# A fused attention, routed-expert and dense-MLP kernel: the first pairs of heads in another order, and products of zeros in two waits of TensorE

## The edit

- SyncE loads q and k of pair 0 in two transfers; VectorE pools q when it is there, spreads the mask, and then pools k.
- GpSimd makes the mask first and the identity matrix behind it.
- GpSimd's first operations on values (the first of two additions that pool v) move ahead of the first normalization, and both normalizations of pair 0 move ahead of the subtraction of pair 1.
- TensorE transposes the local probabilities of pair 0 ahead of the pooled scores of pair 1, and multiplies the values of pair 0 ahead of the pooled scores of pair 2; VectorE takes those transposes right behind the band of pair 1.
- TensorE multiplies zeros 14 times at its start and 16 times behind the local scores of pair 1, into a bank that nothing reads.

```diff
+WARM = (14, 16)
...
-        load_qk(0, 0)
+        sp.dma_start(qk[0][:, 0:KAT], qk_in[0, :, 0:KAT]).then_inc(first_q_loaded, 16)
+        sp.dma_start(qk[0][:, KAT:], qk_in[0, :, KAT:]).then_inc(qk_loaded[0], 16)
         load_qk(1, 1)
...
-        pool.memset(ident[:], 0.0).then_inc(consts_ready, 1)
         pool.memset(mask[:, 1, :], 0.0).then_inc(consts_ready, 1)
-        pool.wait_ge(consts_ready, 2)
-        pool.affine_select(out=ident[:], in_=ident[:], compare_op=ALU.not_equal, fill=1.0, base=0,
-                           pattern=[[-1, P]], channel_multiplier=1).then_inc(consts_ready, 1)
-        pool.wait_ge(consts_ready, 3)
+        pool.wait_ge(consts_ready, 1)
...
+        pool.wait_ge(consts_ready, 9)
+        pool.memset(ident[:], 0.0).then_inc(consts_ready, 1)
+        pool.wait_ge(consts_ready, 10)
+        pool.affine_select(out=ident[:], in_=ident[:], compare_op=ALU.not_equal, fill=1.0, base=0,
+                           pattern=[[-1, P]], channel_multiplier=1).then_inc(consts_ready, 1)
         pool.wait_ge(consts_ready, 11)
...
         subtract_max(0, 0)
+        pool_v(0, 0, 0, 0)
         normalize_local(0, 0)
+        normalize_pooled(0, 0)
         subtract_max(1, 1)
-        normalize_pooled(0, 0)
-        for step in range(2):
-            pool_v(0, 0, 0, step)
+        pool_v(0, 0, 0, 1)
         pair(0, 0, 0, 2)
...
+        def pool_first(a):
+            dve.wait_ge((first_q_loaded, qk_loaded[0])[a], 16)
+            dve.tensor_reduce(qkd[0][:, a, 0:G], qk[0][:, KAT * a:KAT * a + S].rearrange("c (g r) -> c g r", r=FACTOR),
+                              AX, ALU.add).then_inc((first_q_pooled, pooled_qk)[a], 1)
...
-        pool_qk(0, 0, 0)
+        pool_first(0)
         spread_mask()
+        pool_first(1)
         band(0, 0)
...
         band(1, 1)
+        take_local(0)
         pooled_max(1, 1)
...
+        def warm(n):
+            nothing = prob[0][:, NB, :]
+            for _ in range(n):
+                pe.matmul(tr[1][0:WS, 0:WS], nothing, nothing, start=True, stop=True)
...
+        warm(WARM[0])
         local_scores(0, 0, 0)
         pooled_scores(0, 0)
         local_scores(1, 1, 0)
+        warm(WARM[1])
+        pe.wait_ge(consts_ready, 11)
+        turn_local(0, 0)
         pooled_scores(1, 1)
-        pe.wait_ge(consts_ready, 11)
-        pair(0, 0, 0, 2)
+        turn_pooled(0, 0)
+        local_scores(2, 0, 1)
+        local_values(0, 0, 0)
+        pooled_values(0, 0)
+        pooled_scores(2, 0)
         pe.wait_ge(wg_loaded, 16)
```

More of the change, by code:

```diff
@@ L262, in write_program @@
     clear_done = sem("clear_done")
+    first_q_loaded = sem("first_q_loaded")
+    first_q_pooled = sem("first_q_pooled")
     pooled_qk = sem("pooled_qk")
@@ L479, in _ @@
                                pattern=[[1, W]], channel_multiplier=-1).then_inc(consts_ready, 1)
-        pool.wait_ge(consts_ready, 7)
+        pool.wait_ge(consts_ready, 5)
         for quarter in range(4):
@@ L826, in spread_mask @@
         def spread_mask():
-            dve.wait_ge(consts_ready, 11)
+            dve.wait_ge(consts_ready, 9)
             middle = mask[:, 1:2, :]
@@ L900, in pair @@
                 local_reciprocals(m + 1, (i + 1) % 2)
-            take_local(m)
+            if not (isinstance(m, int) and m == 0):
+                take_local(m)
             if left == 0:
@@ L1140, in _ @@
         pe.wait_ge(clear_done, 8)
+        def warm(n):
+            nothing = prob[0][:, NB, :]
+            for _ in range(n):
+                pe.matmul(tr[1][0:WS, 0:WS], nothing, nothing, start=True, stop=True)
         def local_scores(m, par, k2):
             hold(pe, qk_loaded[par], 16 * (k2 + 1))
+            if isinstance(m, int) and m == 0:
+                pe.wait_ge(first_q_loaded, 16)
             if not (isinstance(m, int) and m < 2):
@@ L1155, in pooled_scores @@
             hold(pe, pooled_qk, m + 1)
-            if not (isinstance(m, int) and m == 0):
+            if isinstance(m, int) and m == 0:
+                pe.wait_ge(first_q_pooled, 1)
+            else:
                 hold(pe, pexp_done, PC * m)
```

## What the kernel has to compute

```python
def _attn_ref(q, k, v):                      # (4, 8, 576, 64)
    factor, scale = 4, 1.0 / np.sqrt(64)
    q_d, k_d, v_d = (a.reshape(4, 8, 144, 4, 64).mean(axis=3) for a in (q, k, v))
    out_up = np.repeat(sm_attn(q_d, k_d, v_d), factor, axis=2)      # softmax attention, pooled
    mask = np.abs(pos[:, None] - pos[None, :]) < factor             # local band
    scores = np.where(mask, scale * np.matmul(q, k.transpose(0, 1, 3, 2)), -1e9)
    attn = softmax(scores)
    return out_up + np.matmul(attn, v)

def _moe_ref(x, w_gate, w1, w2):             # x (2304, 512), 8 experts, hidden 1024
    logits = x @ w_gate
    expert_idx, gate_w = argmax(logits), softmax(logits)[argmax]
    # per token: gate_w * relu(x @ w1[e]) @ w2[e]

def _moe2_ref(x, w_in, w_out):               # hidden 2048
    h = x @ w_in
    g = np.where(h >= 1, h, np.where(h <= -1, 0.0, (h + 1) ** 2 / 4))
    return g @ w_out

def reference(**kwargs):
    x = _attn_ref(q, k, v).transpose(0, 2, 1, 3).reshape(2304, 512)
    return _moe2_ref(_moe_ref(x, ...), ...)
```

## The kernel as it stood

| | |
|---|---|
| median of 3 runs | 830.28 us (830.17 to 834.55) |
| the profiled execution | 828.18 us, span 826.3 us, mean granted clock 0.981 |
| PE (matmul) busy | 787.8 us, 95% |
| DVE / ACT / POOL busy | 387.4 / 276.0 / 418.7 us |
| chain that ended last | PE 82%, POOL 9%, issue 3%, DVE 3%, DMA 1%, ACT 1% |

### One profiled run, no edit

One profiled execution on the slowest core, in us unless ns is written; L12 is line 12 of the kernel. 1 busy time (PEld: TensorE's weight loads), 2 busy tenths in 40 slices (PEclk: granted clock), 3 DMA queues, 4 the chain that ended last, 5 costly groups with the idle time before them and its releaser, 6 DMA issues.

```text
span 826.3 us, 18797 instructions
## 1 busy us (share of the span) xinstructions
PE 787.8 (95%) x6410; PEld 681.8 (83%) x6411; DVE 387.4 (47%) x713; ACT 276.0 (33%) x581; POOL 418.7 (51%) x416
## 2 busy tenths in 40 slices
PE   6899984999999999999999999999999999999995
PEld 5677864778788888888799898999989889998984
DVE  7778968465554555554533332332433333242221
ACT  3556650223342233422243232232223224223221
POOL 6678872898786468864463232123214213223222
PEclk9999995999999999999999999999999999999999
DMA  8779952768664356743440010001002002000000
GB/s 252 227 227 271 273 156 61 241 221 211 205 196 149 127 166 205 214 152 116 128 129 1 1 54 24 0 14 65 1 0 77 0 0 77 0 0 39 1 1 38
DMA packets 49128, 89.24 MB, mean 108 GB/s; under 512 B 7040, under 2 KB 16384, under 8 KB 49088
## 3 DMA queue, kind: packets, MB, share of 16 engines
q10 hardware_dynamic: 23040, 41.95, 16.6%
q1 hardware_dynamic: 22608, 35.37, 13.9%
q0 software_dynamic: 3440, 11.38, 4.3%
HBM read 73.58 MB, written 15.10 MB: 107 GB/s over the span
## 4 chain that ended last, share of the span: by engine, by line
PE 82%; POOL 9%; issue 3%; DVE 3%; DMA 1%; ACT 1%; ACTq 0%; POOLq 0%; DVEq 0%; SPq 0%
PE tp L1301 11%; PE tp L1303 11%; PE tp L1302 11%; POOL wts L512 7%; PE pt L1303 5%; PE pt L1302 5%; PE pt L1301 5%; PE xo L1301 4%; PE xo L1303 3%; PE xo L1302 3%; PE sc L1302 3%; PE sc L1303 3%; PE sc L1301 3%; PE xo L1201 2%; POOL xg L585 2%
## 5 line engine op out<-in xcount | busy, mean ns | idle before, releaser
L620 POOL TENSOR_TENSOR act_s<-act_f,act_s 128x384 fp32r<-128x384 f32 x96 | 97.5, 1018 | 278.0 <-ACT act_s L807 277.8
L512 POOL TENSOR_TENSOR wts<-stage,wts 128x512 fp32r<-128x512 f32 x144 | 184.5, 1303 | 67.0 <-ACT wts L700 66.1
L700 ACT CAST wts<-stage 128x512 fp32r<-128x512 f32 x144 | 88.8, 621 | 196.8 <-DMA stage<-in_moe_w 86.7
L1301 PE MATMUL tp<-x2T,wts 128*128 128x384 f32 x384 | 130.7, 340 | 0.0
L1303 PE MATMUL tp<-x2T,wts 128*128 128x384 f32 x384 | 128.9, 336 | 0.0
L1302 PE MATMUL tp<-x2T,wts 128*128 128x384 f32 x384 | 128.7, 335 | 0.0
L805 ACT ACTIVATE clamped<-clamped,mhalf 128x384 f32<-128x384 f32 x96 | 59.2, 617 | 199.1 <-DVE clamped L1112 199.1
L1112 DVE TENSOR_SCALAR clamped<-tp 128x384 f32<-128x384 f32 x96 | 53.5, 558 | 149.3 <-PE tp L1303 149.3
L1116 DVE SCALAR_TENSOR_TENSOR act_f<-tp,clamped 128x384 f32<-128x384 f32 x96 | 53.5, 557 | 66.3 <-ACT clamped L805 66.3
L1303 PE MATMUL pt<-wts,act_s 128*128 128x512 f32 x192 | 75.3, 392 | 0.0
L1302 PE MATMUL pt<-wts,act_s 128*128 128x512 f32 x192 | 75.1, 391 | 0.0
(11 more groups left out here) (195 smaller groups left out, 1317.6 us busy)
## 6 DMA issues: line engine op xcount, KB each, us to landing
stage<-in_moe_w ACTq DMA_DIRECT2D x128, 256.0 KB, 3.0
qk<-in_qk SPq DMA_DIRECT2D x16, 580.0 KB, 6.7
y_rows<-xg SPq DMA_DIRECT2D x21, 260.0 KB, 3.6
x<-y_rows SPq DMA_DIRECT2D x6, 780.0 KB, 4.5
v<-in_v_groups SPq DMA_DIRECT2D x16, 288.0 KB
x_nat<-xb SPq DMA_DIRECT2D x16, 288.0 KB, 4.8
stage<-in_moe_w_in ACTq DMA_DIRECT2D x16, 256.0 KB, 3.4
stage<-in_moe_w_out ACTq DMA_DIRECT2D x16, 256.0 KB, 2.9
```

Of the source, the lines that this page charges most:

```text
L512: pool.tensor_tensor(wts[:, par, 1, cols], stage[:, n % STG, :], wts[:, par, 0, cols], ALU.subtract).then_inc(lo_done, 1)
L620: pool.tensor_tensor(act_s[f % 4][:, 1, :], act_f[f % 4][:], act_s[f % 4][:, 0, :], ALU.subtract).then_inc(act_lo, 1)
L700: act.copy(wts[:, par, 0, n * CH:(n + 1) * CH], stage[:, n % STG, :]).then_inc(hi_done, 1)
L1301: pe.matmul(o, stationary(0), moving(0), start=start, stop=False)
```

## Forecast, written ahead of the run

A chain of latencies, not TensorE's work, bounds the first 20 us; savings of 0.7, 0.8 and 1.5 us make 3 us, 2.5 us reach the second pair's transposes, part is lost to data waits: 827.7 us, range 823.8 to 831.6.

## On the chip

| | before | after |
|---|---|---|
| median of the runs | 830.28 us | 838.03 us (836.33 to 839.23, 4 runs) |
| the profiled execution | 828.18 us, span 826.3 us | 837.86 us, span 836.0 us |
| PE busy | 787.8 us | 793.6 us |
| mean granted clock | 0.981 | 0.976 |
| moved by the DMA engines in the first 30 us | 7.34 MB | 5.90 MB |

What follows compares the result with a forecast made beforehand.

Steps and rivals of the forecast that it cites:

- one more issue, 0.4 us for every later load: On the load queue in the head: one added issue makes every later load near 0.4 us later.
- Half of the pooling off the chain ahead of the mask: First pair, VectorE: half of the 1.35 us pooling no longer runs before the mask is spread, saving about 0.7 us.
- The second pair's subtraction off the chain ahead of the first pair's pooled normalization: First pair's softmax: normalization no longer waits behind that subtraction, saving about 0.8 us; transposes start near 12 us, not 13.7.
- The zeros bring the full speed forward: TensorE, first 20 us: each block of 72 score products saves 0.57 us; some three blocks on the path, 1.5 us.
- 2.5 us reach the second pair's transposes, and part of it is lost to waits for data: Of 3 us for the first pair, 2.5 us reach the transposes at 19.58 us; later data waits take part.
- Everything behind attention shifts by what is left: After attention: all later work moves by the remaining gain, since TensorE is 95% busy.
- The stated other side: Earlier pairs meet unchanged arrivals, a wait like 1.37 us at 34.18 us grows, clock falls: 832.5 us; slower given 0.08.

## Review

### Why the prediction was wrong

The forecast was 827.7 us (823.8 to 831.6), most likely no measurable difference; measured were 838.03 us, 1.0108 of before, clearly slower.

**The main cause.** Two parts of the change, each meant to fill a wait, delay something else that comes by the DMA engines. The larger is the 30 small products of zeros, through their code, a cost that the prediction put at nothing. With q and k back in one transfer and all else of the change kept, the kernel took 1.0111 of before (1.0036 to 1.0187) with the 30 small products, 1.0018 (0.9984 to 1.0053) with the same columns in 4 wide products, and 1.0015 (0.9993 to 1.0037) with none. TensorE is as busy in the first two (22.72 and 22.50 us in the first 30 us), and with the wide products its clock rises earlier, not later. So it is the 120 instructions against 16 that cost 0.9%, about 8 us; by an estimate from the two intervals, 0.1 to 1.8%. With q and k in two transfers, as in the change, taking the zeros out brought 1.0108 down to 1.0041.

TensorE's code comes in packets of 256 instructions over the DMA engines that carry the data. In the kernel with the small products and one transfer, the 450th instruction runs at 13.2 us, and the next packet is needed at the 706th, at 16.5 us. The packet comes at 17.8 to 18.9 us, and TensorE stands for 4.01 us in the middle of the first pair's values. Then the clock is at its lower level for 6.8 us, buffers come free late (q and k of the sixth pair are asked for at 28.5 us, and at 21.5 us with the wide products), and the transfers are short of work: 6.01 MB moved in 30 us, and 7.32 MB with the wide products. With those the packet came 0.9 us after the 450th instruction, and there is no stop. Each stop is read from the one profiled execution of its kernel.

Two things stay open. Why a packet sometimes waits 4 to 6 us and sometimes 0.5 to 1.6 us is not shown; the data's share of the DMA engines was about the same (0.92 and 0.91 from 10 to 20 us) with the small and the wide products. And a stop is not always dear: with neither zeros nor two transfers TensorE stood 2.63 us for its code at 37.0 us, and the kernel took 1.0015 of before. That the stop costs more in the head fits the buffers that come free late there, but no run moves a stop and nothing else.

**The second cause: q and k in two transfers.** The prediction priced this as one more issue, 0.4 us for every later load. The term was mis-sized by far. In all seven kernels here with two transfers the last share of the second pair's q and k landed at 8.7 to 9.4 us, in the four with one at 5.9 to 6.3 us; for the third pair it is 16.1 to 20.2 us against 12.8 to 13.2 us. Put into the kernel before and nothing else, the two transfers cost 0.63% (0.31 to 0.96), about 5 us. In the changed kernel with wide zeros two transfers took 1.0064 and one took 1.0018; without zeros it was 1.0041 and 1.0015. The two causes do not add up: with the small products and one transfer the time is 1.0111, with both 1.0108, as one wait takes the place of the other (4.01 us for code alone, or 2.52 us for q and k and 2.92 us for code).

How two transfers of the same bytes put the DMA engines out of step is not settled. The shares of the second pair's q and k landed within 0.4 us of each other before (5.5 to 5.9) and within 3.4 us after (5.6 to 9.0). The Trainium skill, DMA: Bandwidth & Descriptors, section "Why a DMA increments its semaphore by 16 and not by 1", says that a transfer is spread over the largest number of engines up to 16 that divides the outermost dimension of both its sides, here its rows; the trace agrees, as v in groups (72 rows) landed in 12 shares and a window transfer (40 rows) in 10. So some engines carry more than others in any case: of the third pair's q and k, 6 shares had landed by 11.9 us and 10 came from 12.5 us on before, and 6 by 12.3 us and 10 from 14.2 us on after. Why one transfer more in front makes them differ by more is open.

**Half of the pooling off the chain ahead of the mask, 0.7 us: wrong, with a gain by luck.** The first pair's masked scores started at 6.38 us, 0.46 us earlier than before. But both halves of the pooling, 0.75 us each, still run ahead of them on VectorE; the second half only moved behind the spreading of the mask. The rows of the kernel after:

```profile
3.78 0.75 DVE L849 TENSOR_REDUCE qkd<-qk 128x144 f32<-128x576 f32 x1 [2.26 <-DMA qk<-in_qk]
...
5.48 0.75 DVE L849 TENSOR_REDUCE qkd<-qk 128x144 f32<-128x576 f32 x1
...
6.38 0.53 DVE L857 TENSOR_TENSOR prob<-sc,mask 128x360 f32<-128x360 f32 x1
```

The masked scores before, and in the changed kernel with q and k in one transfer, where the pooling is still in two halves:

```profile
6.84 0.53 DVE L847 TENSOR_TENSOR prob<-sc,mask 128x360 f32<-128x360 f32 x1 [0.17 <-DVE mask L834]
```

```profile
6.92 0.52 DVE L856 TENSOR_TENSOR prob<-sc,mask 128x360 f32<-128x360 f32 x1
```

So the split of the pooling gained at most 0.1 us: from the landing of q and k it is 2.38 us (4.54 to 6.92), and 2.49 us before (4.35 to 6.84). The 0.46 us came from q and k in two transfers, whose q was there at 3.76 us, where q and k in one landed at 4.35 us.

**The second pair's subtraction off the chain ahead of the first pair's pooled normalization, 0.8 us, with the transposes near 12 us instead of 13.7: wrong.** The reading behind it was off: before, four of the five transposes of local probabilities had started at 12.21 us, and only the fifth and the pooled ones came from 13.68 us on; after, it is 12.68 and 14.86 us. The new order took the second pair's subtraction out of the way of the pooled normalization, but other things ended last: the normalization started at 12.85 us (12.72 before). The second pair's q and k, landed at 9.0 us, kept VectorE from the first pair's sum until 10.29 us. GpSimd now takes the first values ahead of the normalization, and they were not there until 10.52 us. And an addition of 128x3 elements on VectorE took 1.58 us while GpSimd worked, where the same took 0.17 us at 10.46 us before. With one transfer and wide zeros the normalization did start at 11.65 us. The prediction moved one row and left the arrival times of everything else where they were.

**The zeros bring the full speed forward: right from 6.4 us on.** 72 score products took 0.86 us at 9.13 us; without zeros they took 1.42 us at 8.92 us. The first 72, right behind the first 14 products of zeros, still took 1.43 us, as before. (Three blocks at 0.57 us each are 1.7 us, not the 1.5 us of the sum.) What the prediction left out is that the products are also instructions.

**2.5 us reach the second pair's transposes, and part of it is lost to waits for data: wrong in its premise.** Even where the head was in fact faster, no time came of it. With one transfer and wide zeros the values of the first pair started at 15.1 us (before: 17.5 us), but those of the last pair at 122.8 us (before: 118.7 us). The time from issue to landing of q and k between 60 and 112 us is, before:

```profile
DMA to landing us min/median/max: 6.7/7.0/8.6
```

and with one transfer and wide zeros:

```profile
DMA to landing us min/median/max: 7.7/10.5/12.0
```

The stretch from 80 to 100 us (us, then busy time of PE, PEld, DVE, ACT, POOL, the granted clock, the DMA share and GB/s), before and then with one transfer and wide zeros:

```profile
80.00:100.00 20.00, 19.67 (x636) 15.88 (x634) 18.28 (x39) 13.55 (x46) 17.78 (x20) 1.00 0.94 278
```

```profile
80.00:100.00 20.00, 16.70 (x503) 13.32 (x493) 13.91 (x31) 10.03 (x32) 15.30 (x18) 1.00 0.91 247
```

Before, TensorE is busy for 19.67 of these 20 us; with the earlier head it is busy for 16.70 us. The DMA engines are over 90% busy in both, but move less in the second, and why is not shown. In these two traces the lead of the head is lost in this stretch: the values of the tenth pair still start 0.7 us earlier (81.5 against 82.2 us), those of the thirteenth 4.3 us later (105.6 against 101.3 us). "Everything behind attention shifts by what is left" was nearly right, only that the shift went the other way: the attention ended 12.7 us later than before, and the dense layer began 9.7 us later.

**The stated other side**, 832.5 us by a longer wait for data with a drop of the clock behind it, named the right kind of event. In the trace the two waits are 2.52 and 2.92 us, and the clock was at its lower level from 20.3 to 30.6 us, 10.2 us, where it was there for 3.4 us behind the 1.37 us wait of before. But the arrival times were not unchanged, as it had them, and the 1.37 us wait that it took as its model is itself one for code (at number 1474). The range ended short of the result because a stretch with DMA engines 97% busy was taken for a small loss of the gain, where delays of what comes by these engines set the time.

### What to carry to other kernels

Where the DMA engines are nearly full (0.9 busy or more here), price a change in the head by what it does to arrivals: list what lands when, of data and of code, and ask which of it a new transfer or new instructions push back. Fill a wait with few wide instructions, not with many small ones: the same columns of zeros in 16 instead of 120 instructions changed the time by 0.9% (an estimate of 0.1 to 1.8% by the intervals). And test each part of such a change alone: here the parts that were left without the two costly ones came to 1.0015 of before.

### What the runs showed of the hardware

- TensorE can stand for its code for microseconds in straight code: 4.01 us (small zeros, one transfer), 2.92 us (the change) and, with the old orders of work, 3.28 us. Each time the stop ended 1.4 to 1.6 us after the end of a packet of 16,384 bytes (0.7 us after it in the 1.37 us stop of before), and each stop was at an instruction whose number is 194 plus a multiple of 256 (706, 706, 1218; 1474 before). In the profile it shows only as "issue", in the middle of a row of equal products. The Trainium skill, Runtime: NRT & Kernel Launch, section "Instruction fetch mechanics", calls the cost of crossing such a border mostly hidden; here, at number 706, it is hidden where the packet starts 0.5 to 1.6 us after number 450 has run, and not where it starts after 4.7 or 6.1 us; with the old orders of work it started after 3.7 us, behind which TensorE was waiting for q and k anyway.
- One transfer of 580 KB in two halves of 290 KB made later transfers about 3 us (second pair) and 3 to 7 us (third pair) late, far more than its issue of 0.4 us; the first of the second pair's shares came within 0.3 us of before.
- A semaphore increment on TensorE took about 0.15 us, and an iteration of a loop around one small product 0.40 us, where the unrolled products took 0.13 us each (16 in 2.08 us) at the higher clock.
